# First chunk of a chunked linear attention: tree shared by VectorE and GpSimd, attend in the final layout, weight splits and loads re-ordered, dummy matmuls behind each level

## The edit

In chunk 0, VectorE makes the first level of the tree, and GpSimd makes each later level just ahead of the key updates that use it. Attend comes ahead of the transposition of the keys; it uses a copy of v that the host has spread over 128 columns per pair of heads, so that its output stands in the layout that the norm needs, and neither eviction nor repack is left: the norm reads the accumulator itself. The state of chunk 0 is copied instead of scaled and added. Of the eighteen weight steps of the first layer ScalarE makes ten high parts in the first chunk (before: six); VectorE makes four low parts there and six in the first item (before: four and fourteen), GpSimd two behind the first chunk and six behind the attention of chunk 1. The queue issues weight loads 0 to 11 ahead of chunk 1's loads (before: 0 to 5). A dummy Silu loads ScalarE's table early. Three dummy matmuls follow each of chunk 0's levels, two follow attend, eighteen stand at the start (before: twelve) and ten ahead of the first item (before: fourteen).

```diff
-FIRST = dict(diag=(9, 13), r_flat=(None, None), k_token=15, kt_copy=(20, 21), attend=16, evict=(17, 18),
-             sums=(18, 19), s_update=33, mean=19, inverse=20, newton=22, norm=24, split=25)
+FIRST = dict(diag=(9, 13), r_flat=(None, None), k_token=17, kt_copy=(19, 19), attend=16, evict=(17, 18),
+             sums=(None, None), s_update=29, mean=18, inverse=20, newton=22, norm=24, split=25)
...
-WARM_FIRST, WARM_LEVEL, WARM_TAIL, WARM_BETWEEN = 12, 0, 0, 14
+WARM_FIRST, WARM_LEVEL, WARM_TAIL, WARM_BETWEEN = 18, 3, 2, 10
...
-EARLY_HI = (2, 3, 4, 5, 6, 7)
-EARLY_LO = (12, 13, 14, 15)
-SPLIT_STEPS = (0, 1, 2, 3, 4, 4, 4, 5, 5, 6, 6, 8, 9, 9)
+EARLY_HI = {0: (0, 1, 2), 2: (3, 4), 4: (5,), 28: (6, 7), 29: (8,), 30: (9,)}
+FIRST_HI = {0: (10,), 1: (11,), 2: (12,), 3: (13,), 4: (14,), 5: (15,), 6: (16,), 7: (17,)}
+EARLY_LO = {11: (0, 1), 13: (2,), 14: (3,)}
+POOL_LO = (4, 5, 12, 13, 14, 15, 16, 17)
+POOL_EARLY = 2
+FIRST_LO = {0: (6,), 1: (7,), 2: (8,), 3: (9,), 4: (10,), 5: (11,)}
...
-        first_squares = hid[0:ROWS, 1].rearrange("p (g t) -> p g t", g=PAIRS)
+        first_squares = [part.rearrange("p (k t) -> p k t", k=KD) for part in (place["sq"][:, 0:KD * C], hid[:, 1, 0:KD * C])]
...
+        v_wide = [place[name][:, 0:B * DM].rearrange("p (c k h f) -> p c k h f", c=B, k=KD, h=2)
+                  for name in ("flat", "xr")]
...
+        def double_products(engine, L):
+            two = block_products(L).rearrange("p (b two) -> p b two", two=2)
+            return engine.tensor_tensor(block_products(2 * L), two[:, :, 0], two[:, :, 1], ALU.mult)
...
-            load_v(0)
-            sp.dma_start(gcol[:], g_col).then_inc(g_in, 16)
...
-            for s in range(RAW_SLOTS):
+            for s in range(RAW_SLOTS - 2):
+                raw_load(s)
+            for part in range(2):
+                sp.dma_start(v_wide[part], v_first[:, part]).then_inc(v_first_in, 16)
+            sp.dma_start(gcol[:], g_col).then_inc(g_in, 16)
+            load_v(0)
+            for s in range(RAW_SLOTS - 2, 2 * RAW_SLOTS):
...
-                    if q != 1:
-                        load_wr(q + 1)
+                    load_wr(q + 1)
...
-                repack(q)
+                if q:
+                    repack(q)
...
-                    for s in range(RAW_SLOTS, RAW_SLOTS + 10):
-                        raw_load(s)
-                    load_wr(2)
-                    for s in range(RAW_SLOTS + 10, NSTEPS):
+                    for s in range(2 * RAW_SLOTS, NSTEPS):
...
-            nc.gpsimd.memset(place["flat"], 0.0).then_inc(pool_set, 1)
+            nc.gpsimd.memset(place["st"], 0.0).then_inc(pool_set, 1)
+            def tree_step(q, n):
+                L = LEVELS[n]
+                if n:
+                    pool.wait_ge(tree_done, q * NL + n)
+                if q and L == LEVELS[-1]:
+                    pool.wait_ge(s_upd, chunk_n(q - 1, B - 1))
+                double_products(nc.gpsimd, L).then_inc(tree_done, 1)
             def build_tree(q):
...
-                if q:
-                    pool.wait_ge(r_upd, r_update_n(q, 0, 0) - 1)
-                for L in LEVELS:
-                    if q and L == LEVELS[-1]:
-                        pool.wait_ge(s_upd, chunk_n(q - 1, B - 1))
-                    two = block_products(L).rearrange("p (b two) -> p b two", two=2)
-                    nc.gpsimd.tensor_tensor(block_products(2 * L), two[:, :, 0], two[:, :, 1], ALU.mult)\
-                      .then_inc(tree_done, 1)
-                    if L < LEVELS[-1]:
-                        pool.wait_ge(tree_done, q * NL + LEVELS.index(L) + 1)
+                pool.wait_ge(r_upd, r_update_n(q, 0, 0) - 1)
+                for n in range(NL):
+                    tree_step(q, n)
...
-            for q in range(NQ):
+            pool.wait_ge(w_in, 16)
+            for li in range(NL):
+                if li:
+                    tree_step(0, li)
+                for c in range(B):
+                    update_k(0, li, c)
+            pool.wait_ge(k_upd, update_n(0, NL - 1, B - 1))
+            pool.wait_ge(y_done, B)
+            nc.gpsimd.memset(place["flat"][ROWB // 2:ROWB], 0.0).then_inc(pool_set, 1)
+            pool.wait_ge(pool_set, 4)
+            for n in POOL_LO[:POOL_EARLY]:
+                low_part(nc.gpsimd, pool, n).then_inc(wlo_pool, 1)
+            for q in range(1, NQ):
+                if q <= 2:
+                    pool.wait_ge(wlo_pool, (POOL_EARLY, len(POOL_LO))[q - 1])
...
+                if q == 1:
+                    pool.wait_ge(k_upd, update_n(q, NL - 1, B - 1))
+                    for n in POOL_LO[POOL_EARLY:]:
+                        low_part(nc.gpsimd, pool, n).then_inc(wlo_pool, 1)
...
+                    if q == 0:
+                        nc.scalar.activation(hid[:, 0, 0:1], ones[:, 0:1], ACT.Silu)
...
-            nc.vector.memset(y_ps[:], 0.0).then_inc(zeroed, 1)
-            nc.vector.memset(o_ps[0][:], 0.0).then_inc(zeroed, 1)
-            nc.vector.memset(place["st"], 0.0).then_inc(zeroed, 1)
+            dve.wait_ge(w_in, 16)
+            double_products(nc.vector, LEVELS[0]).then_inc(tree_done, 1)
             def split_lo(n):
...
-                for rows in HALF:
-                    own = both[rows, :, rows]
-                    tot = block_products(C)[rows].rearrange("p (g o) -> p g o", o=1)\
-                        .broadcast_to([D, B * PAIRS, D])
-                    ins = nc.vector.tensor_tensor(own, own, tot, ALU.mult)
-                link(ins)
-                for rows in HALF:
-                    own = both[rows, :, rows]
-                    last = nc.vector.tensor_tensor(own, own, up[rows], ALU.add)
+                if q == 0:
+                    dve.wait_ge(pool_set, 3)
+                    for rows in HALF:
+                        last = nc.vector.tensor_copy(both[rows, :, rows], up[rows])
...
-            def first_evict(c):
-                dve.wait_ge(squared, chunk_n(0, c))
-                t = slice(c * C, (c + 1) * C)
-                yy = y_bank(0, c)[0:ROWS, :].rearrange("p (g t) -> p g t", g=PAIRS)
-                nc.vector.tensor_copy(y3[0:ROWS, t], yy[:, KD, :])
-                nc.vector.tensor_copy(xr[0:ROWS, :, t], yy[:, 0:KD, :]).then_inc(y_copied, 1)
...
-                    dve.wait_ge(repacked[i], 32 * (q + 1))
-                    if q == 0 and i == 0:
+                    if q:
+                        dve.wait_ge(repacked[i], 32 * q)
+                        last = nc.vector.scalar_tensor_tensor(xr[:, i], xr[:, i], gcol[:, i:i + 1], inv,
+                                                              ALU.mult, ALU.mult)
+                    else:
...
-                    nc.vector.scalar_tensor_tensor(xr[:, i], xr[:, i], gcol[:, i:i + 1], inv,
-                                                   ALU.mult, ALU.mult).then_inc(xn_done, 1)
+                        for c in range(B):
+                            t = slice(c * C, (c + 1) * C)
+                            last = nc.vector.scalar_tensor_tensor(xr[:, i, t], y_rows(0, c)[:, i], gcol[:, i:i + 1],
+                                                                  inv[:, t], ALU.mult, ALU.mult)
+                    last.then_inc(xn_done, 1)
...
-                if k in EARLY_LO:
-                    split_lo(EARLY_LO.index(k))
+                for n in EARLY_LO.get(k, ()):
+                    split_lo(n)
...
             def state_product(q, c):
...
+                if q == 0 and c == 0:
+                    pe.wait_ge(v_in, 16)
...
+                if q == 0:
+                    first_attend(c)
+                    return
...
-                    if q:
-                        pe.wait_ge(ms_read, q)
-                if q == 0:
-                    pe.wait_ge(zeroed, 5)
-                elif c and q < NQ - 1:
+                    pe.wait_ge(ms_read, q)
+                elif q < NQ - 1:
...
+            def first_attend(c):
+                if c == 0:
+                    pe.wait_ge(v_first_in, 32)
+                for k in range(KD):
+                    for part in range(2):
+                        for half in range(2):
+                            o = y_bank(0, c)[ROWB * half:ROWB * (half + 1), k * C:(k + 1) * C]
+                            h = 2 * (KD if part else k) + half
+                            last = nc.tensor.matmul(o, v_wide[part][:, c, k, half, :], amat[:, c, h, :],
+                                                    start=part == 0, stop=part == 1)
+                last.then_inc(y_done, 1)
             def first_sum(c):
...
-                for p in range(PAIRS):
-                    ins = nc.tensor.matmul(mean_bank(0)[:, c * C:(c + 1) * C], ones[0:ROWS, :],
-                                           squares_of(0, c)[:, p, :], start=p == 0, stop=p == PAIRS - 1)
-                    if p == PAIRS - 2:
+                for k in range(KD):
+                    ins = nc.tensor.matmul(mean_bank(0)[:, c * C:(c + 1) * C], ones[:, :],
```

(155 more changed lines are left out.)

## The program it belongs to

```python
for t in range(S):
    cur = einsum('bhd,bhe->bhde', u * k[t], v[t])
    y[t] = einsum('bhd,bhde->bhe', r[t], state + cur)
    state = w[t][..., None] * state + einsum('bhd,bhe->bhde', k[t], v[t])
x = y.transpose(0, 2, 1, 3).reshape(B * S, H * D)
xn = x / sqrt(mean(x * x, -1) + 1e-6) * rms_g
x = (silu(xn @ w_gate) * (xn @ w_val)) @ w_out     # first layer
return ((x @ w_a) * (x @ w_b)) @ w_out2             # second layer
```

## Baseline

| what | value |
|---|---|
| time, median of 3 runs | 590.9 us (590.44 to 591.25) |
| profiled execution: its own time / its span | 589.17 us / 587.4 us |
| mean granted TensorE clock, whole span | 0.979 |
| granted clock, 10 to 20 us / 20 to 30 us / 30 to 40 us | 0.64 / 0.50 / 0.84 |
| busy: PE, DVE, ACT, POOL | 553.2, 291.5, 244.8, 106.5 us |
| load of k to landing, median | 4.7 us |
| scaling of chunk 1's k by u on ScalarE, four instructions | 1.69 us |

### Profiler output for the unedited kernel

How to read it: one execution, slowest core, us unless ns; L and a number is a source line. 1 busy time by engine, 2 the same in 40 slices (tenths; PEclk the granted TensorE clock), 3 DMA queues, 4 the chain that set the end, 5 groups by cost and what they waited for, 6 DMA issues and landing times.

```text
span 587.4 us, 13828 instructions
## 1 busy us (share of the span) xinstructions
PE 553.2 (94%) x5922; PEld 486.2 (83%) x5922; DVE 291.5 (50%) x538; ACT 244.8 (42%) x532; POOL 106.5 (18%) x132
## 2 busy tenths in 40 slices
PE   5688878999999999999999999999999999999997
PEld 5477778889888898989889998888888888888885
DVE  5788658773585469366825577322132221322211
ACT  2651875365528433853465556312232122321222
POOL 6835311360046015402500000000000000000000
PEclk9589998999999999999999999999999999999999
DMA  8243271102110301210002900000001000010001
GB/s 225 97 144 108 59 191 42 34 3 64 31 35 15 80 2 35 59 35 3 3 2 72 417 4 0 1 0 1 0 2 54 1 1 0 0 55 1 0 2 54
DMA packets 10669, 28.35 MB, mean 48 GB/s; under 512 B 1840, under 2 KB 4848, under 8 KB 9840
## 3 DMA queue, kind: packets, MB, share of 16 engines
q1 hardware_dynamic: 10208, 26.88, 14.6%
q10 hardware_dynamic: 400, 0.58, 0.4%
HBM read 24.51 MB, written 2.36 MB: 46 GB/s over the span
## 4 chain that ended last, share of the span: by engine, by line
PE 71%; DVE 13%; ACT 6%; issue 5%; POOL 2%; DMA 1%; SPq 1%; DVEq 0%; ACTq 0%
PE g_ps L1015 7%; PE v_ps L1015 7%; PE g_ps L1016 7%; PE g_ps L1017 7%; PE v_ps L1017 7%; PE v_ps L1016 7%; PE o_ps L1021 6%; PE o_ps L1015 4%; PE o_ps L1016 4%; PE o_ps L1017 4%; PE o_ps L1022 3%; DVE arena L707 2%; DVE w_lo L353 2%; PE a_ps L911 2%; DVE arena L774 2%
## 5 line engine op out<-in xcount | busy, mean ns | idle before, releaser
L849 DVE TENSOR_TENSOR hid<-v_ps,hid 128x256 f32<-128x256 f32 (+1 forms) x108 | 55.4, 513 | 196.9 <-PE v_ps L1017 174.5
L660 ACT ACTIVATE h_both<-hid 128x256 fp32r<-128x256 f32 (+1 forms) x108 | 52.7, 488 | 169.4 <-DVE hid L849 169.0
L1015 PE MATMUL g_ps<-x_hi,w_hi 128*128 128x256 f32 (+1 forms) x324 | 105.6, 326 | 3.1 <-ACT hid L644 2.6
L1015 PE MATMUL v_ps<-x_hi,w_hi 128*128 128x256 f32 (+1 forms) x324 | 105.7, 326 | 0.0
L1016 PE MATMUL g_ps<-x_lo,w_hi 128*128 128x256 f32 (+1 forms) x324 | 103.4, 319 | 0.0
L1017 PE MATMUL g_ps<-x_hi,w_lo 128*128 128x256 f32 (+1 forms) x324 | 103.4, 319 | 0.0
L1016 PE MATMUL v_ps<-x_lo,w_hi 128*128 128x256 f32 (+1 forms) x324 | 103.2, 318 | 0.0
L1017 PE MATMUL v_ps<-x_hi,w_lo 128*128 128x256 f32 (+1 forms) x324 | 103.0, 318 | 0.0
L644 ACT ACTIVATE hid<-g_ps 128x256 f32<-128x256 f32 (+1 forms) x108 | 49.0, 454 | 126.1 <-PE g_ps L1017 125.5
L477 POOL TENSOR_TENSOR arena<-arena 112x256 f32<-112x256 f32 x82 | 79.7, 987 | 102.9 <-PE a_ps L911 91.4
L1021 PE MATMUL o_ps<-h_both,w_hi 128*128 128x512 f32 x216 | 82.2, 410 | 3.1 <-DVE w_lo L353 3.1
(11 more groups left out here) (94 smaller groups left out, 688.6 us busy)
## 6 DMA issues: line engine op xcount, KB each, us to landing
x<-wts SPq DMA_DIRECT2D x18, 384.0 KB, 4.8
arena<-wts SPq DMA_DIRECT2D x6, 1152.0 KB, 11.2
arena<-w_t SPq DMA_DIRECT2D x6, 448.0 KB, 4.6
arena<-r_t SPq DMA_DIRECT2D x12, 192.0 KB, 3.5
arena<-v_s SPq DMA_DIRECT2D x6, 384.0 KB, 3.3
arena<-k_t SPq DMA_DIRECT2D x5, 448.0 KB, 4.7
out<-x SPq DMA_DIRECT2D x4, 384.0 KB, 2.9
out<-x SPq DMA_DIRECT2D x3, 256.0 KB, 2.2
```

Of the source, the lines that this page charges most:

```text
L660: nc.scalar.activation(h_part(i, h_hi), hid[:, i % 2, 0:width(n)], ACT.Copy)\
L849: nc.vector.tensor_tensor(both, v_ps[:, 0:width(n)], both, ALU.mult).then_inc(hid_done, 1)
L1015: nc.tensor.matmul(o, w_hi[w][:, f], hi, start=start, stop=False)
```

## Forecast, written ahead of the run

TensorE was taken to wait up to 41 us for GpSimd's key updates, weight splits and the repack, and to idle in the first item. Gains of 1 + 5.5 = 6.5 us gave 584.4 us, range 576 to 592.

## Measured

The kernel now needs 0.57% more time.

The changed kernel takes 594.59 us (median), the kernel before 591.39 us beside it: the ratio is 1.0057, 95% interval 1.0042 to 1.0072. It is slower by about 3.2 us; 584.4 us, faster, was forecast. In the two profiled executions the spans are 591.6 and 587.4 us.

What follows compares the result with a forecast made beforehand.

Steps and rivals of the forecast that it cites:

- That these loads would hold the gain back: Chunk 1's first level: r and k loads behind weight loads 10 and 11 give 43.4 us against 44.41, about 1 us kept.
- That attend would be done near 30 us, and the first gate matmul come at 35: First chunk: attend done near 30 us; the removals alone bring the first gate matmul from 40.96 to about 35 us.
- the 6 us: Gain forecast on the way to the first gate matmul, from 40.96 to about 35 us.
- That taking away the repack and the splits ahead of it would bring a large part of the 6 us up to the first gate matmul: First chunk: repack, its copies, the splits and part of the 4.31 us tree off the path; gate matmul at about 35 us.
- That the clock behind a wait needs no term: Chunk 1's start and first item: the sum, 1 + 5.5 us, held no term for TensorE's clock.
- That the first item would give back 5.5 us: First expert item: fewer splits on VectorE and ScalarE return 5.5 us of TensorE's waiting, the 3.1 us on weight splits first.
- The other side that I named: Late chunk-1 loads and tree push first levels past 47 us; GpSimd's six later low parts come late: about 594 us; slower 0.17.

## Afterwards

### Why the prediction was wrong

The main cause of the loss is that chunk 1's loads come too late. In the changed kernel the queue issues them behind weight loads 10 and 11, which wait until GpSimd has made two low parts, and GpSimd makes these only behind attend. k is issued at 40.69 us instead of 30.22 and chunk 1's first level starts 5.54 us later; TensorE, 6.2 us idle, then runs at half its clock, and from there to the first hidden product it takes 1.3 us more. With these loads put ahead of weight loads 10 and 11 alone, the kernel took 591.52 us instead of 594.59 (590.98 before, ratio 1.0014, interval 0.9990 to 1.0038); with the scaling of k ahead on ScalarE as well, 588.63 us (ratio 0.9974, 0.9952 to 0.9995). With only these loads made late in the kernel before, that took 594.12 us (1.0068, 1.0045 to 1.0091). So late loads are enough to make such a loss, and putting them back takes it from 0.57% to 0.14%, which is within noise. The other 2.9 us, from 591.52 to 588.63 us, are a second delay of the change, which had hidden behind the wait for k: the scaling stands behind four high parts on ScalarE (3.03 us), and the prediction's way to that level left these out.

Point by point:

- **That these loads would hold the gain back: right as a mechanism, wrong in size and sign.** I gave the way to chunk 1's first level as attend done at 30, clearing 1, two low parts 6, k landing 4.7, scaling 1.7, together 43.4 us, and kept 1 us. By the trace: attend done at 34.1, clearing done at 35.2, two low parts 3.6, then 1.8 us in the queue for weight load 11, w and r, which I had left out, k landing 7.4, scaling 1.7: 49.95 us. The terms that failed are attend (4.1 us), k's landing (2.7 us: I took the median of all loads of k, and this one went out among weights, w, r and v) and the queue (1.8 us); the low parts were too dear by 2.4 us. The same 448 KB landed in 3.5 us before, in 7.43 us here and in 10.5 us when it went out 4.4 us behind the first of four weight loads. On the order of transfers the Trainium skill's page "DMA: Bandwidth & Descriptors", section "Queues, rings and completion order", says that each DMA engine takes descriptors in ring order; these landing times fit that, though no trace here shows the order in a ring. With the loads of w, r and k put ahead, k still went out at 34.67 us instead of 30.22, right behind the transposition of the keys, which the change moved behind attend: that, too, the prediction left out.
- **That attend would be done near 30 us, and the first gate matmul come at 35: wrong.** GpSimd's key updates did start 4.5 us earlier (8.30 instead of 12.85 us), but ended 0.9 us later, at 29.9 (levels are counted from 0 to 6). The tree's later steps moved in between the updates (2.8 us); at level 3 TensorE stood 1.7 us without a cause that the trace names; and the two updates of level 5 took 3.89 us beside two weight splits on VectorE. With loads and scaling ahead, the pair took 3.37 us, and 2.15 us once these splits were moved behind the levels; the gate matmul then came at 39.52 us, 1.7 us ahead of the kernel with the loads alone moved, without any gain at chunk 1's first level, which still waited for k. Behind attend, the first operation of the root's correction took 1.32 us beside GpSimd's low parts instead of 0.42; with the low parts on VectorE it took 0.42 us again and the gate matmul came at 39.87 us. So neither comes near the 6 us. The other causes were read from the trace, not tried.
- **That taking away the repack and the splits ahead of it would bring a large part of the 6 us up to the first gate matmul: wrong.** By the trace of the kernel before, the repack (from 35.20 us, its last part landing at 40.69) ran beside the sums, the root and its correction. VectorE's three norm operations waited 1.5 us for it in all:

```profile
38.97 0.48 DVE L806 SCALAR_TENSOR_TENSOR arena<-arena,gcol 128x256 f32<-128x256 f32 x1 [0.60 <-DMA arena<-arena]
...
40.69 0.48 DVE L806 SCALAR_TENSOR_TENSOR arena<-arena,gcol 128x256 f32<-128x256 f32 x1 [0.90 <-DMA arena<-arena]
```

  The first gate matmul before stood behind dummy matmuls that ran from 37.8 to about 41 us, and the four splits (28.47 to 33.85 us) ended only 0.3 us behind attend (33.58), which ran beside them.
- **That the clock behind a wait needs no term: wrong.** From 50 to 55 us the granted clock is 0.50 against 1.00 before, and step 0 takes 5.17 us from chunk 1's first level to the hidden product instead of 3.85. With loads and scaling ahead the clock is 1.00 from 50 to 55 us, and this stretch takes 4.31 us. How much of the rest is the clock's was not tried.
- **That the first item would give back 5.5 us: right in sign, half in size.** From step 0 to step 11 it takes 54.77 us instead of 57.41, 2.64 us less. The waits for weight splits and for the sum of squares went (3.1 us each), but 3.1 us of waiting for ScalarE's gate came. The clearest place is step 8: it takes 7.5 us against 5.7. The state update's first two operations on VectorE take 2.17 us with a low part on GpSimd beside them (1.11 before), and on ScalarE a high part (0.83 us) stands between the root and the gate, where before none did. That was read from the trace and not tried. With loads and scaling ahead, the same eleven steps take 54.40 us, 3.0 less than before, so about half of the 5.5 us was to be had.
- **The other side that I named, late chunk-1 loads and a time of about 594 us, is what happened,** with a chance of 0.17. Of its two halves the late loads were enough; GpSimd's later low parts, which took 1.8 to 2.2 us each and not 3, were in place in the kernel that took 588.63 us.
- **The dummy matmuls are not the cause.** With those of before the kernel took 593.92 us, ratio 1.0052 (1.0030 to 1.0074), beside 1.0057 with them.

### What to carry to other kernels

When a change moves loads in a queue that works strictly in order, write down for every load behind them who frees its buffer, and follow that engine's program: a load that waits for a late instruction holds the next stage's inputs, however early their own buffers are free. Add a stretch up only from what ended its waits: an early start of a chain (4.5 us here) and a copy that runs beside others (the repack) are no gain until the last wait of the stretch moves. And where two changes stand in one (a lighter item, a later load), a run with the queue's order alone put back separates them at once: here it turned 0.57% slower into no difference, and one more move into 0.26% faster.

### What the runs showed of the hardware

- VectorE and GpSimd slowed each other in both pairs tried. Two key updates on GpSimd took 3.37 to 3.89 us while VectorE made weight splits and 2.15 us without them; an operation of VectorE with two inputs in SBUF took 1.30 to 1.32 us beside a low part on GpSimd and 0.42 us without it. The Trainium skill's page "SBUF — State Buffer", section "Who interferes with whom", says that an instruction of VectorE with two SBUF inputs contends with one of GpSimd that reads SBUF; these two pairs of runs agree.
- A low part on GpSimd took 1.8 us, three times a key update that runs undisturbed (0.61 us), not three times the mean of all key updates in the kernel before (987 ns), from which the prediction worked out 3 us.
- Dummy matmuls behind each level held the clock in part: in the kernel after, the granted clock is 1.00 up to 18 us, 0.50 from 20 to 24 us, after TensorE had stood 1.7 us at level 3, and 0.78 from 24 to 30 us. In the same kernel with the dummies of before it is 0.56 from 10 to 15 us and 0.50 from 15 to 30 us. The higher clock bought nothing that can be told from noise: 594.59 us with them and 593.92 us without.
